# Layer one's first chunk of tokens: from 2, 3, 3 and 4 tiles per chunk to three chunks of 4, the first in parts

## What was changed

The chunks become three of four tiles. The first goes in parts: tiles 0 and 1 through weight tiles 0 to 9 (256 columns), tiles 2 and 3 through the same ten, and all four through weight tiles 10 and 11 (512 columns); `out_ps` collects both halves of the chunk in its columns. There are 46 steps: 20 of 256 columns and 26 of 512. The pieces of attention get new steps, and GpSimd's order follows them. Layer two is as before.

```diff
-TILES1 = (2, 3, 3, 4)
-START1 = (0, 2, 5, 8)
-CHUNKS1 = len(TILES1)
-FIRST = TILES1[0]
-
-
-
-BESIDE = {2: (0, 1, 2, 4), 3: (4, 5, 6, 7), 4: (7, 8, 9, 10), 5: (11, 12, 13, 14), 6: (15, 16, 17, 18),
-          7: (19, 20, 21, 22), 8: (22, 23, 24, 25), 9: (25, 26, 27, 28), 10: (28, 29, 30, 31),
-          11: (31, 32, 33, 34)}
+FIRST = 2
 NF1, NF2 = FF1 // P, FF2 // P
+
+
+
+
+SPLIT = 10
+STEPS = ([(t0, FIRST, f) for t0 in (0, FIRST) for f in range(SPLIT)]
+         + [(0, CHUNK_TILES, f) for f in range(SPLIT, NF1)]
+         + [(c * CHUNK_TILES, CHUNK_TILES, f) for c in range(1, CHUNKS) for f in range(NF1)])
+STEPS1 = len(STEPS)
+LAST1 = [max(s for s, (t0, _, _) in enumerate(STEPS) if t0 < (c + 1) * CHUNK_TILES) for c in range(CHUNKS)]
+
+
+BESIDE = {2: (0, 1, 2, 3), 3: (3, 4, 5, 6), 4: (7, 8, 9, 10), 5: (10, 11, 12, 14), 6: (14, 15, 16, 17),
+          7: (17, 18, 19, 20), 8: (20, 21, 22, 23), 9: (23, 24, 25, 26), 10: (26, 27, 28, 29),
+          11: (29, 30, 31, 32)}
...
+            lo_weights(2)
+            lo_weights(3)
+            exponents(3)
+            lo_weights(4)
+            inverse_rms(2)
+            lo_weights(5)
+            lo_weights(6)
+            inverse_rms(3)
+            exponents(4)
+            for i in (7, 8, 9):
                 lo_weights(i)
-            exponents(3)
-            lo_weights(5)
-            inverse_rms(2)
-            for i in (6, 7, 8):
-                lo_weights(i)
-            exponents(4)
-            inverse_rms(3)
-            for i in (9, 10, 11):
-                lo_weights(i)
-
-            for n in range(5, TILES):
+            exponents(5)
+            inverse_rms(4)
+            lo_weights(10)
+            exponents(6)
+            inverse_rms(5)
+            lo_weights(11)
+
+            for n in range(7, TILES):
...
             def x2_high(c):
-                act.wait_ge(out_done, after(NF1 * (c + 1) - 1))
-                cols, n = cols1(c), TILES1[c] * P
+                act.wait_ge(out_done, after(LAST1[c]))
+                cols, n = cols2(c), CHUNK
...
+            def gate(s):
+                t0, tiles, f = STEPS[s]
+                if t0 == 0:
                     wait_lo(pe, f)
+                if f == 0 and s > 0:
+                    pe.wait_ge(x_done, t0 + tiles)
                 pe.wait_ge(gate_used, s)
-                in_product(gate_ps, w1_sb[:, f, :], 0, LO1, cols1(c), TILES1[c] * P,
+                in_product(gate_ps, w1_sb[:, f, :], 0, LO1, cols1(s), width(s),
                            tiles=FIRST if s == 0 else 0).then_inc(in_done, 1)
...
+            def out1(s):
                 pe.wait_ge(h_done, s + 1)
+                t0, tiles, f = STEPS[s]
+                c, t = divmod(t0, CHUNK_TILES)
+
+                cols = slice(t * P, (t + tiles) * P)
 
                 def free(k):
                     if f == 0 and c >= 1:
                         pe.wait_ge(x2_taken, KT * (c - 1) + k + 1)
 
                 w = w1_sb[:, f, :]
...
-                        nc.tensor.matmul(out_ps[k][:, 0:n], lhs, rhs[:, r, 0:n],
-                                         start=(f == 0 and j == 0), stop=(f == NF1 - 1 and j == 2))
+                        nc.tensor.matmul(out_ps[k][:, cols], lhs, rhs[:, r, 0:n],
+                                         start=(f == 0 and t == 0 and j == 0), stop=(f == NF1 - 1 and j == 2))
                 free(2)
                 for j, rhs in enumerate((h_hi, h_lo)):
-                    last = nc.tensor.matmul(out_ps[2][:, 0:n], w[:, W1M:W1M + P], rhs[:, r, 0:n],
-                                            start=(f == 0 and j == 0), stop=(f == NF1 - 1 and j == 1))
+                    last = nc.tensor.matmul(out_ps[2][:, cols], w[:, W1M:W1M + P], rhs[:, r, 0:n],
+                                            start=(f == 0 and t == 0 and j == 0), stop=(f == NF1 - 1 and j == 1))
...
+                    pe.wait_ge(x2_done, c + 1)
```

More of the change, by code:

```diff
@@ L251, in build @@
         block = ctx.enter_context(nc.Block())
-        STEPS1 = CHUNKS1 * NF1
         LAST2 = GROUPS * CHUNKS * GF - 1
@@ L265, in wait_lo, with cols1, width, cols2 @@
             eng.wait_ge(w_lo, i + 1 if i < DVE_W else i)
-        def cols1(c):
-            return slice(START1[c] * P, (START1[c] + TILES1[c]) * P)
+        def cols1(s):
+            t0, tiles, _ = STEPS[s]
+            return slice(t0 * P, (t0 + tiles) * P)
+        def width(s):
+            return STEPS[s][1] * P if s < STEPS1 else CHUNK
+        def cols2(c):
+            return slice(c * CHUNK, (c + 1) * CHUNK)
         @block.sync
@@ L330, in _ @@
             load_att(4)
-            for i in (10, 11):
+            for i in range(10, NF1):
                 load_raw(i, W1RAW, w1[i, :, :])
@@ L402, in _ @@
             exponents(2)
-            for i in (2, 3, 4):
-                lo_weights(i)
-            exponents(3)
-            lo_weights(5)
-            inverse_rms(2)
-            for i in (6, 7, 8):
-                lo_weights(i)
-            exponents(4)
-            inverse_rms(3)
-            for i in (9, 10, 11):
-                lo_weights(i)
-            for n in range(5, TILES):
+            lo_weights(2)
[8 more added lines that the diff above has]
+            for i in (7, 8, 9):
+                lo_weights(i)
+            exponents(5)
[5 more added lines that the diff above has]
+            for n in range(7, TILES):
                 exponents(n)
@@ L537, in _ @@
             decay(2)
[L539 to L566, removed]
+            first1(0, width(0))
+            high(0, 0, width(0))
+            for s in range(1, STEPS1 + 1):
+                work = beside(s - 1)
+                for n in work["R"]:
+                    ogate(n)
+                if EARLY_W + s - 1 < NF1:
+                    hi_weights(EARLY_W + s - 1)
+                if LAST1[-2] < s - 1 <= LAST1[-2] + GF:
+                    hi_weights(NF1 + s - 2 - LAST1[-2])
+                if s < STEPS1:
+                    first1(s, width(s))
+                else:
+                    first2(s, s % RING)
+                for n in work["O"]:
+                    square(n)
+                for n in work["T"]:
+                    x_high(n)
+                high(s, s % RING, width(s))
+                for n in work["O"]:
+                    normalise(n)
+                for n in beside(s)["S"]:
+                    decay(n)
+                if s - 1 in LAST1:
+                    x2_high(LAST1.index(s - 1))
             for c in range(CHUNKS):
@@ L810, in _ @@
             x_low(1)
[L812 to L842, removed]
+            gated(0, width(0))
+            hidden1(0, width(0))
+            low(0, 0, width(0))
+            for s in range(1, STEPS1 + 1):
+                work = beside(s - 1)
+                for n in work["S"]:
+                    weigh_keys(n)
+                    scores(n, 0)
+                    scores(n, 1)
+                for n in work["O"]:
+                    finish(n)
+                if s < STEPS1:
+                    gated(s, width(s))
+                for n in work["R"]:
+                    from_state(n)
+                for n in work["T"]:
+                    x_low(n)
+                if s < STEPS1:
+                    hidden1(s, width(s))
+                else:
+                    hidden2(s, s % RING)
+                low(s, s % RING, width(s))
+                if s - 2 in LAST1:
+                    x2_odd(LAST1.index(s - 2))
+                for n in work["R"]:
+                    update_state(n)
+                if s - 1 in LAST1:
+                    x2_low(LAST1.index(s - 1))
             def steps2(s0, s1):
@@ L855, in _ @@
             step2(STEPS1 + 1)
-            x2_odd(CHUNKS1 - 1)
+            x2_odd(CHUNKS - 1)
             steps2(STEPS1 + RING, STEPS1 + (CHUNKS + 1) * GF)
@@ L952, in in_product, with value @@
                 return last
-            def gate(s, c, f):
-                if c == 0:
+            def gate(s):
+                t0, tiles, f = STEPS[s]
+                if t0 == 0:
                     wait_lo(pe, f)
+                if f == 0 and s > 0:
+                    pe.wait_ge(x_done, t0 + tiles)
                 pe.wait_ge(gate_used, s)
-                in_product(gate_ps, w1_sb[:, f, :], 0, LO1, cols1(c), TILES1[c] * P,
+                in_product(gate_ps, w1_sb[:, f, :], 0, LO1, cols1(s), width(s),
                            tiles=FIRST if s == 0 else 0).then_inc(in_done, 1)
-            def value(s, c, f):
+            def value(s):
                 pe.wait_ge(hid_done, after(s - 1))
-                in_product(value_ps, w1_sb[:, f, :], KT * P, LO1, cols1(c), TILES1[c] * P)\
+                in_product(value_ps, w1_sb[:, STEPS[s][2], :], KT * P, LO1, cols1(s), width(s))\
                     .then_inc(in_done, 1)
-            def out1(s, c, f):
+            def out1(s):
                 pe.wait_ge(h_done, s + 1)
+                t0, tiles, f = STEPS[s]
+                c, t = divmod(t0, CHUNK_TILES)
```

(27 more changed lines are left out.)

## What the kernel has to compute

```python
# attention-like recurrence over 1536 tokens (12 tiles of 128), 8 heads of 40
C = f_stab * C + i_stab * outer(v_t, k_t)
n = f_stab * n + i_stab * k_t
y_t = sigmoid(o_gate_t) * (C @ q_t) / max(|n . q_t|, 1)
# layer one, d_model 320, d_ff 1536
xn = x / sqrt(mean(x * x) + 1e-6) * rms_g
x = (silu(xn @ w_gate) * (xn @ w_val)) @ w_out
# layer two, d_ff 2048
h = x @ w_in
return max(0.01 * h, h) @ w_out2
```

## The kernel as it stood

| | |
|---|---|
| time, median of 3 | 470.92 us (468.7 to 471.12) |
| the profiled execution | 469.76 us, span 468.0 us |
| TensorE matmul busy | 430.9 us (92%) |
| VectorE busy | 265.5 us (57%) |
| ScalarE busy | 180.3 us (39%) |
| GpSimd busy | 102.5 us (22%) |
| 30 to 92 us: TensorE, VectorE, GpSimd busy | 52.65, 45.18, 42.33 of 62.00 us |
| 92 to 151 us | 58.03, 40.81, 11.49 of 59.00 us |
| 151 to 222 us | 65.78, 52.51, 9.13 of 71.00 us |
| 222 to 290 us | 68.00, 29.23, 13.68 of 68.00 us |

### Profiler output for the unedited kernel

The page is one execution under the profiler, slowest core; times in us unless marked ns, Lnnn a source line. Parts: engine busy times, 40 slices in busy tenths (PEclk is TensorE's granted clock), DMA queues, the critical chain, the costliest instruction groups (busy, mean ns, idle before and its releaser), DMA issues.

```text
span 468.0 us, 8976 instructions
## 1 busy us (share of the span) xinstructions
PE 430.9 (92%) x3634; PEld 387.2 (83%) x3634; DVE 265.5 (57%) x492; ACT 180.3 (39%) x350; POOL 102.5 (22%) x93
## 2 busy tenths in 40 slices
PE   1658897899999879999999999999999999999997
PEld 1658886889999869899888888888999899989996
DVE  7768768576668687776553333733343433353534
ACT  1563562434324333243433322655334343333332
POOL 1488847303213032100133300442000000000000
PEclk9979899899999999999999999999999999999999
DMA  5867451303123031300021210220000000010101
GB/s 157 291 222 258 169 183 61 117 4 115 55 65 113 5 117 52 115 1 1 29 66 62 62 32 0 63 92 1 0 0 1 2 0 1 0 57 0 57 0 56
DMA packets 21446, 31.41 MB, mean 67 GB/s; under 512 B 1328, under 2 KB 15296, under 8 KB 21408
## 3 DMA queue, kind: packets, MB, share of 16 engines
q1 hardware_dynamic: 21408, 30.87, 20.6%
HBM read 28.85 MB, written 2.02 MB: 66 GB/s over the span
## 4 chain that ended last, share of the span: by engine, by line
PE 68%; DVE 16%; issue 7%; ACT 4%; DMA 2%; POOL 1%; DVEq 0%; SPq 0%; POOLq 0%; ACTq 0%
PE gate_ps L951 20%; PE value_ps L951 19%; PE out_ps L1017 9%; PE out_ps L980 6%; PE even_ps L1017 3%; PE c_ps L1017 3%; PE odd_ps L1017 3%; ACT h_hi L500 2%; PE out_ps L984 2%; DVE hid L754 2%; DVE act_buf L748 2%; DVE state L694 1%; DVE h_lo L767 1%; DMA expo<-decay_scratch 1%; DVE kw L659 1%
## 5 line engine op out<-in xcount | busy, mean ns | idle before, releaser
L767 DVE TENSOR_TENSOR h_lo<-hid,h_hi 128x512 fp32r<-128x512 f32 (+2 forms) x96 | 75.8, 789 | 62.1 <-ACT h_hi L500 62.1
L500 ACT ACTIVATE h_hi<-hid 128x512 fp32r<-128x512 f32 (+2 forms) x96 | 55.5, 579 | 133.4 <-DVE hid L754 95.2
L951 PE MATMUL gate_ps<-x_hi,w_sb 128*128 128x512 f32 (+2 forms) x288 | 70.0, 365 | 15.5 <-DVE act_buf L748 12.7
L951 PE MATMUL value_ps<-x_hi,w_sb 128*128 128x512 f32 (+2 forms) x288 | 70.3, 366 | 0.0
L951 PEld LDWEIGHTS gate_ps<-x_hi,w_sb 128*128 128x128 f32 x288 | 49.0, 190 | 23.7 <-issue 9.2
L951 PEld LDWEIGHTS value_ps<-x_hi,w_sb 128*128 128x128 f32 x288 | 49.6, 192 | 4.8
L980 PE MATMUL out_ps<-h_hi,w_sb 128*128 128x384 f32 (+2 forms) x192 | 49.4, 341 | 0.0
L748 DVE SCALAR_TENSOR_TENSOR act_buf<-act_buf,gate_ps 128x384 f32<-128x384 f32 (+2 forms) x48 | 26.4, 550 | 32.5 <-ACT act_buf L488 32.5
L393 POOL TENSOR_TENSOR w_sb<-raw,w_sb 128x704 fp32r<-128x704 f32 x16 | 27.4, 1716 | 75.7 <-ACT w_sb L482 75.7
L1017 PE MATMUL out_ps<-w_sb,h_hi 128*128 128x320 f32 x192 | 42.8, 308 | 0.0
L951 PE MATMUL value_ps<-x_lo,w_sb 128*128 128x512 f32 (+2 forms) x144 | 40.3, 362 | 0.0
(11 more groups left out here) (168 smaller groups left out, 767.8 us busy)
## 6 DMA issues: line engine op xcount, KB each, us to landing
raw<-in_w SPq DMA_DIRECT2D x12, 544.0 KB, 5.2
expo<-decay_scratch SPq DMA_DIRECT2D x12, 512.0 KB, 5.6
att_sb<-in_tok SPq DMA_DIRECT2D x12, 484.0 KB, 4.7
raw<-in_w SPq DMA_DIRECT2D x16, 352.0 KB, 2.9
att_sb<-in_qk SPq DMA_DIRECT2D x24, 160.0 KB
out_y<-y_acc SPq DMA_DIRECT2D x12, 160.0 KB, 1.9
consts_sb<-in_consts SPq DMA_DIRECT2D x1, 129.5 KB, 3.1
gates_sb<-in_gates SPq DMA_DIRECT2D x1, 96.0 KB, 2.6
```

What stands on the lines that cost most here:

```text
L500: nc.scalar.activation(h_hi[:, r, 0:n], hid[:, r, 0:n], ACT.Copy).then_inc(hi_done, 1)
L767: nc.vector.tensor_tensor(h_lo[:, r, 0:n], hid[:, r, 0:n], h_hi[:, r, 0:n].bitcast(F32), ALU.subtract).then_inc(h_done, 1)
L951: last = nc.tensor.matmul(ps[:, 0:n], lhs, rhs, start=(j == 0), stop=(j == len(xs) - 1))
```

## Measured

New time over old: 1.0112, so slower.

The changed kernel takes 474.73 us (median of 4 runs, 474.14 to 477.51), beside 470.1 us for the kernel before (median of 4; with a fourth run beside the three from ahead of the prediction). The ratio is 1.0112, with a 95% interval of 1.006 to 1.0164: slower by 1.1%. The profiled execution took 474.21 us with a span of 472.4 us, 4.4 us more than the span before.

What follows compares the result with a forecast made beforehand. TensorE was taken to set the pace, waiting for VectorE in narrow steps. Attention costing + 5.3 us there and - 4.3 us in wide steps summed to + 1.0 us on 470.9 us; the forecast was 472 us, range 466 to 478 us.

Steps and rivals of the forecast that it cites:

- a sum of +1.0 us: Attention tiles changing step width: + 5.3 us in narrow steps and - 4.3 us in wide ones, on 470.9 us.
- the three chances: Whole kernel: 0.27 for faster by over 0.5%, 0.36 for within, 0.37 for slower.
- What moves is the attention: Layer one: matmul cost stays the same, so only attention tiles moving between step widths change the time, + 1.0 us.
- GpSimd has by then done with most weights: Later narrow steps: weight splitting is mostly over, so 1 us per tile comes off, making + 7.8 us + 5.3 us.
- the matmuls of layer one cost the same: Layer one: 200.8 us of matmuls before and 200.9 us after; the two saved steps save nothing in themselves.
- The price of attention in narrow steps: 256-column steps: 7.9 us per tile less 1 us, against 4.8 us before; about 2.5 tiles move there, + 5.3 us.
- The gain in wide steps: 512-column steps: 3.8 us per tile instead of 4.8 us for 4.25 tiles, with chunk-start waits vanishing, - 4.3 us.
- The balance from step 10 on: Later steps of layer one: narrow-step loss of 5.3 us against wide-step gain of 4.3 us, together + 1.0 us.
- The named way to the other side: Later narrow steps hide attention as well as 384-column steps did, leaving only the wide-step gain: about 466.5 us; no separate chance.

Runs made afterwards that it cites:

- the one with the exponents too: Changed kernel with GpSimd making weight tiles 7 and 8 and the exponents of tile 4 before waiting for tile 3's square sum: 468.69 us, ratio 0.9972.
- old chunks and early pieces: Kernel before, with attention pieces of tiles 2 and 3 at the changed kernel's steps and weight tiles 7 and 8 ahead of GpSimd's wait: 472.68 us.

## Review

### Why the prediction was right or wrong

**The time lay in the range, the sum behind it did not hold.** The forecast was 472 us (466 to 478) from a sum of +1.0 us; the kernel took 474.73 us. The sum had no term for what made the kernel slower (+8.5 us in the first ten steps), and for the rest it gave +1.0 us where the trace shows -4.3. The two errors offset each other in part, so that the time lay in the range by luck. Of the three chances, 0.37 for slower was the largest by 0.01 only.

**The main cause of the slowdown** is the new order of GpSimd's queue, which came with the change beside the new chunks. It puts the low parts of weight tiles 7 and 8 behind GpSimd's wait for the square sum of attention tile 3 and behind the exponents of tile 4. GpSimd stood idle for 8.93 us, the gate product of step 7 waited 8.43 us for weight tile 7, and TensorE's clock then stood at 1.2 GHz for 5.6 us (granted clock 0.50 to 0.52). With only these two weight tiles moved ahead of both, the changed kernel took 465.82 us instead of 474.73, and with the order put into a kernel with the old chunks, that one took 479.7 us instead of 472.68.

**The step of the prediction that failed** is "What moves is the attention": the sum had terms only for attention tiles that change their step width after step 11, and put steps 0 to 9 at nothing without a reason. They took 56.29 us in place of 47.75. What moved there was the order of GpSimd's queue. The forecast took GpSimd only as a load, in "GpSimd has by then done with most weights"; that much held, since GpSimd had all but weight tiles 10 and 11 done at 75.3 us, before step 10 at 86.14 us. It did not look at GpSimd as a queue with an order. The list of calls was in the diff, and TensorE needs weight tile 7 at step 7, while the end of attention tile 3, on which the new order hangs it, is itself only worked out by VectorE beside step 6. In the kernel before, weight tiles 6, 7 and 8 stood ahead of that wait.

**That the matmuls of layer one cost the same** was right: 200.8 and 200.9 us in the sum, and the columns are equal, 18432 both times.

**The price of attention in narrow steps** was taken as 6.9 us per tile: 7.9 us as the kernel before showed it in steps 8 to 10, less 1 us since the weights are done. It came out lower. Steps 10 to 19 of the changed kernel take 132.86 - 86.14 = 46.7 us; 27.9 us of it are layer matmuls, and 18.8 us for 12 pieces, three tiles' worth, are 6.3 us per tile. The 7.9 us were even counted low: TensorE's small matmuls of one of the four pieces (S of tile 4, 65.23 to 66.39 us) lie ahead of the three steps, so a whole tile cost about 9 us there, an estimate. Part of that price was VectorE's operations stretched by GpSimd's work, first on a weight tile (to 76.25 us), then on the exponents of tile 5 (76.22 to 79.35 us). Timelines of VectorE and then of GpSimd in the kernel before in steps 9 and 10, then of VectorE in the changed kernel in the same steps:

```profile
74.19 1.88 DVE L767 TENSOR_TENSOR h_lo<-hid,h_hi 128x256 fp32r<-128x256 f32 x1 [0.48 <-ACT h_hi L500]
...
77.62 0.77 DVE L767 TENSOR_TENSOR h_lo<-hid,h_hi 128x256 fp32r<-128x256 f32 x1 [0.49 <-ACT h_hi L500]
78.31 1.55 DVE L694 TENSOR_TENSOR state<-state,dec_tab 40x164 f32<-40x164 f32 x2
```

```profile
76.22 1.90 POOL L363 TENSOR_TENSOR expo<-expo,c_tab 128x1024 f32<-128x1024 f32 x1
78.26 1.09 POOL L366 TENSOR_SCALAR_AFFINE_SELECT expo<-expo 128x1024 f32<-128x1024 f32 x1
```

```profile
82.09 0.61 DVE L784 TENSOR_TENSOR h_lo<-hid,h_hi 128x256 fp32r<-128x256 f32 x1 [0.48 <-ACT h_hi L520]
...
86.37 0.43 DVE L784 TENSOR_TENSOR h_lo<-hid,h_hi 128x256 fp32r<-128x256 f32 x1 [0.49 <-ACT h_hi L520]
86.72 0.66 DVE L711 TENSOR_TENSOR state<-state,dec_tab 40x164 f32<-40x164 f32 x2
```

The three rows of VectorE sum to 4.20 us before and 1.70 us after. The gate product of step 11 waited 2.79 us for VectorE before and 0.36 us after. In the later narrow steps, 12 to 19, these two operations stay at 0.42 to 0.47 and 0.65 us; a third one, the making of `kw`, still took 1.91 us at 109.82 us, beside GpSimd's exponents, where it takes 0.49 us without them. How much of the fall from 9 to 6.3 us comes from this was not measured by a run of its own.

**The gain in wide steps** was taken as 3.8 us per tile in place of 4.8; steps 20 to 33 take 226.44 - 132.86 = 93.6 us, 78.1 of them layer matmuls, so 15.5 us for 4.5 tiles, 3.4 us per tile in the forecast's way of counting (3.6 us if the `out_ps` product of the first of these steps is counted with the 256 columns that it has). The wait of 1.6 us at the start of the third chunk, where the old kernel waited for the x of tile 7, is gone.

**The balance from step 10 on** was forecast as +1.0 us and measured as -4.3 us. With the measured prices, the forecast's own sum gives 2.5 x (6.3 - 4.8) - 4.25 x (4.8 - 3.4) = -2.2 us. By the trace, steps 10 and 11, which the sum had left at the old price, give -2.1 us: 12.15 us before, 10.08 us after (77.39 to 89.54, and 86.14 to 96.22). VectorE no longer ran late in them, and the stretch at 1.2 GHz that followed its 2.79 us in the kernel before (granted clock 0.50 from 84.7 to 86.0 us) is gone. From step 12 to the last chunk it was 132.91 us before and 130.22 us after, -2.7 us, and 0.4 us of matmuls moved into the last chunk. The tiles were a little off too: of those 6.75 tiles, 2.25 came into narrow steps and 4.5 into wide ones, where the forecast had 2.5 and 4.25. In steps 0 to 9 the sum had nothing, and they cost +8.5 us.

**The named way to the other side**, about 466.5 us if the narrow steps hide the attention well once the weights are split, is close to what the new chunks do without the queue's wait, 465.82 us. Only part of its reason held: at 6.3 us per tile the later narrow steps still hide the attention less well than the old 384-column steps at 4.8, and the gain came from the wide steps and from steps 10 and 11. The kernel that reached that time is not the changed one either, but one with the queue's order mended.

### What to carry to other kernels

When a schedule is changed, read the helper engines' queues as well as the busy engine's: for each wait in a queue, ask what ready work stands behind it and at which step that work is needed. A share of busy time says nothing about that; here an engine busy for 22% of the span made the busy one idle for 8.4 us. And a price read from one stage (7.9 us of attention per tile) carries that stage's neighbours with it; look at what stretched its operations before using it for another stage. A change with two parts can hide a gain: with two weight tiles moved ahead in the queue, the same new chunks are 0.75% faster than the kernel before.

### What the runs showed of the hardware

**VectorE's operations with both inputs in SBUF stretch when a long operation of GpSimd is under way.** The 256-column subtraction that makes `h_lo` takes 0.42 or 0.43 us when GpSimd is idle. At 74.19 us in the kernel before it took 1.88 us, and GpSimd's row there ran from 73.40 to 75.79 us:

```profile
73.40 2.39 POOL L385 TENSOR_TENSOR w_sb<-raw,w_sb 128x1024 fp32r<-128x1024 f32 x1
```

The operation ended 0.3 us after that row. Where the subtraction began first it was not stretched: at 67.63 us in the kernel before it took 0.43 us, and the next weight tile of GpSimd began at 67.84 us. The operations of 256 columns with one input in PSUM (`act_buf`, `hid`) kept their 0.40 to 0.42 us throughout. The Trainium skill, "SBUF — State Buffer", section "Who interferes with whom", says that a VectorE instruction with two SBUF inputs contends with a GpSimd instruction that reads SBUF, that the port pair they share is an exclusive lock, and that the order of issue decides who blocks. The traces here agree: the stretched rows end shortly after GpSimd's.

**The clock differed between executions of the same instructions.** Between steps 1 and 2 the two new-chunk runs with moved weights do the same work, yet it took 37.67 - 33.83 = 3.84 us in one and 39.61 - 34.96 = 4.65 us in the other. Busy times by stretch from 34 to 37 us, the granted clock third from the end, first the run with the weights alone moved, then the one with the exponents too:

```profile
34.00:37.00 3.00, 2.88 (x24) 2.67 (x24) 2.90 (x4) 1.19 (x2) 3.00 (x3) 1.00 0.97 308
```

```profile
34.00:37.00 3.00, 3.00 (x19) 2.78 (x18) 2.85 (x4) 1.01 (x2) 3.00 (x3) 0.50 0.88 279
```

One was back at 2.4 GHz, the other still at 1.2 GHz. So 0.8 us between two single executions need not come from an edit, and with step 0, which took 4.95 us in one and 5.87 in the other, it is 1.7 us. The 16 runs of the kernel before lie up to 2.8 us apart (468.47 to 471.27).

**TensorE stood still in the middle of a product.** With the old chunks and early pieces it was idle for 2.50 us between two matmuls of one group of eight, where the program has no wait; with the weight tiles behind the wait it was 2.53 us at the same place. With the new chunks it was 1.13 us with the weights first and 0.61 us with the exponents first too; the changed kernel has no such stretch there. All four follow the burst of 112 small matmuls of the attention. The DMA engines don't sort them: in the stretch itself their share was 0.74 with 2.50 us, 0.12 with 2.53 us and 0.91 with 1.13 us. The profile names no releaser, and the cause stays open.
